# Taking the tokens-before product out of PSUM ahead of the next masking, and making the second-width slot ids in the up half

**Profiler page.** The page is one execution under the profiler, slowest core; times in us unless marked ns, Lnnn a source line. Parts: engine busy times, 40 slices in busy tenths (PEclk is TensorE's granted clock), DMA queues, the critical chain, the costliest instruction groups (busy, mean ns, idle before and its releaser), DMA issues.

```text
span 390.7 us, 8696 instructions
## 1 busy us (share of the span) xinstructions
PE 342.6 (88%) x2881; PEld 320.3 (82%) x2882; DVE 219.3 (56%) x475; ACT 169.9 (43%) x333; POOL 146.8 (38%) x140
## 2 busy tenths in 40 slices
PE   5997959789786669976999999999999999999990
PEld 2997858778752669976999999999999998999980
DVE  1445656563651527644565576667667667577740
ACT  2343304122221426453446555556556555556630
POOL 3644636574255300523044132422523523501314
PEclk9899969898999969999899999999999999999997
DMA  8766958697352958943164454645545545540101
GB/s 312 285 240 242 317 201 288 228 322 254 113 198 89 334 195 293 337 153 137 70 210 162 141 163 160 219 136 198 201 149 207 200 150 196 177 152 2 61 1 54
DMA packets 23350, 73.71 MB, mean 189 GB/s; under 512 B 5642, under 2 KB 5642, under 8 KB 23312
## 3 DMA queue, kind: packets, MB, share of 16 engines
q1 hardware_dynamic: 15696, 57.40, 41.8%
q0 software_dynamic: 7328, 14.81, 11.0%
q10 hardware_dynamic: 288, 1.05, 0.7%
HBM read 63.79 MB, written 19.19 MB: 212 GB/s over the span
## 4 chain that ended last, share of the span: by engine, by line
PE 82%; issue 9%; DMA 3%; DVE 2%; ACT 1%; POOL 1%; POOLq 1%; ACTq 0%; DVEq 0%
PE bank L556 19%; PE bank L560 17%; PE bank L558 17%; PE bank L486 5%; PE bank L452 5%; PE bank L435 5%; PE bank L473 5%; PE bank L463 3%; PE bank L543 3%; PE bank L548 2%; DMA kv_raw<-in_kv 2%; DVE w_lo L807 1%; DMA x_gat<-x_rows,fetch_row 1%; ACT w_hi L677 1%; DMA x_rows<-x_nat,row_of 1%
## 5 line engine op out<-in xcount | busy, mean ns | idle before, releaser
L556 PE MATMUL bank<-m_hi,w_hi 128*128 x512 | 157.2, 307 | 15.8 <-issue 11.3
L558 PE MATMUL bank<-m_hi,w_lo 128*128 x512 | 154.1, 301 | 0.0
L560 PE MATMUL bank<-m_lo,w_hi 128*128 x512 | 154.0, 301 | 0.0
L556 PEld LDWEIGHTS bank<-m_hi,w_hi 128*128 128x128 f32 x512 | 97.5, 191 | 20.9 <-issue 20.7
L807 DVE TENSOR_TENSOR w_lo<-w_raw,w_hi 128x512 fp32r<-128x512 f32 x128 | 88.6, 692 | 38.4 <-ACT w_hi L677 38.2
L558 PEld LDWEIGHTS bank<-m_hi,w_lo 128*128 128x128 f32 x512 | 97.6, 191 | 0.0
L560 PEld LDWEIGHTS bank<-m_lo,w_hi 128*128 128x128 f32 x512 | 97.5, 190 | 0.0
L677 ACT ACTIVATE w_hi<-w_raw 128x512 fp32r<-128x512 f32 x128 | 80.3, 627 | 20.6 <-PE bank L560 19.6
L363 POOL DMA_INDIRECT x_gat<-x_rows,fetch_row x24 | 27.6, 1149 | 96.0 <-DVE slot_gate L910 88.4
L948 DVE SCALAR_TENSOR_TENSOR m_lo<-bank,m_hi 128x384 fp32r<-128x384 f32 x64 | 35.7, 557 | 48.7 <-ACT m_hi L731 48.7
L731 ACT ACTIVATE m_hi<-bank 128x384 fp32r<-128x384 f32 x64 | 31.5, 492 | 59.8 <-PE bank L560 59.8
(11 more groups left out here) (78 smaller groups left out, 340.2 us busy)
## 6 DMA issues: line engine op xcount, KB each, us to landing
w_raw<-in_weights SPq DMA_DIRECT2D x64, 512.0 KB, 3.3
qk_raw<-in_qk SPq DMA_DIRECT2D x18, 512.0 KB, 5.4
kv_raw<-in_kv SPq DMA_DIRECT2D x17, 512.0 KB, 6.2
out<-zeros SPq DMA_DIRECT2D x8, 576.0 KB, 6.4
x_gat<-x_rows,fetch_row POOLq DMA_INDIRECT x40, 3.8
out<-y_nat,slot_id POOLq DMA_INDIRECT x40, 2.7
mask<-in_mask ACTq DMA_DIRECT2D x1, 512.0 KB, 4.8
kv_raw<-in_kv ACTq DMA_DIRECT2D x1, 512.0 KB, 7.2
```

What stands on the lines that cost most here:

```text
L556: pe.matmul(dst[:, 0:n], w_hi[slot][:, k, :], m_hi[:, row, cols].rearrange("p a n -> p (a n)"), start=(k == 0), stop=False)
L558: pe.matmul(dst[:, 0:n], w_lo[slot][:, k, :], m_hi[:, row, cols].rearrange("p a n -> p (a n)"), start=False, stop=False)
L560: last = pe.matmul(dst[:, 0:n], w_hi[slot][:, k, :], m_lo[:, row, cols].rearrange("p a n -> p (a n)"), start=False, stop=(k == DC - 1))
```

**Old kernel.**

| what | value |
| --- | --- |
| median of 3 runs | 392.9 us (391.08 to 393.96) |
| profiled execution | 392.57 us, span 390.7 us |
| busy PE / DVE / ACT / POOL | 342.6 / 219.3 / 169.9 / 146.8 us |
| granted TensorE clock, mean | 0.954 |
| PE busy in 20 to 60 us and in 60 to 100 us | 33.6 and 35.5 us of 40 |
| DMA share and rate in the same stretches | 0.69, 241 GB/s and 0.78, 277 GB/s |
| PE busy in 170 to 380 us | 202.6 us of 210 |

**Reference program.**

```python
scores = scale * np.matmul(q, k.transpose(0, 1, 3, 2))
ret = scores * Dmat[None]                 # Dmat = gamma_h ** (i - j) for i >= j, else 0
x = np.matmul(ret, v).transpose(0, 2, 1, 3).reshape(2304, 512)
logits = x @ w_gate
expert_idx = np.argmax(logits, axis=1)    # one expert of 8 for each token
gate_w = softmax(logits)[arange, expert_idx]
pos[i] = number of earlier tokens of the same expert; kept if pos[i] < capacity
h = relu(disp @ w1)                       # 512 -> 1024, per expert
y = h @ w2                                # 1024 -> 512
out[i] = gate_w[i] * y[expert_idx[i], pos[i]]
```

**Modification.** VectorE's multiplication by the one-hot choice becomes a function of its own, `take_before`, and stands before the masking of the next scores. For the last groups, the order of `weigh` and `place` is exchanged. The slot ids of the second width are made after the fourth product of the expert's up half and no longer at the end of the expert.

```diff
-            def place(r):
+            def take_before(r):
                 first, last = ROUTED[r]
                 dve.wait_ge(before_made, r + 1)
                 dve.tensor_tensor(mine[:, first:last, :], before_ps[r], onehot[:, first:last, :], ALU.mult
                                   ).then_inc(before_taken, 1)
+
+            def place(r):
+
+                first, last = ROUTED[r]
                 dve.wait_ge(before_taken, r + 1)
...
             for n in range(NCH):
                 copy_state(n)
+                for r, (first, last) in enumerate(ROUTED):
+                    if n == last + 1:
+                        take_before(r)
                 if n + 1 < NCH:
                     mask_scores(n + 1)
                 for r, (first, last) in enumerate(ROUTED):
                     if n == last:
                         pick_expert(r)
                         add_seen(r)
-                    if n == last + 1 or n == last == NCH - 1:
+                    if n == last + 1:
                         weigh(r)
                         place(r)
+                    if n == last == NCH - 1:
+                        take_before(r)
+                        place(r)
+                        weigh(r)
...
             pick_expert(len(ROUTED) - 1)
+            take_before(len(ROUTED) - 1)
+            place(len(ROUTED) - 1)
             weigh(len(ROUTED) - 1)
-            place(len(ROUTED) - 1)
...
                     split_lo(e * GROUPS + f + SLOTS)
-                    if f == DC - 1 and e > 0:
-                        scale_y1(e - 1)
+                    if f == DC - 1:
+                        if e > 0:
+                            scale_y1(e - 1)
+                        take_second_slots(e)
...
                         dve.sem_inc(xs_made, NA)
-                take_second_slots(e)
```

**Forecast.** TensorE was taken to set the first stage's pace, idling 12.9 us before the state product, and to be 96% busy between the two stretches. 392.9 - 8.5 (first stage) - 4.2 (end) = 380.2 us, range 375.5 to 386 us.

**Effect.** Faster: a run takes 5.1% less time than it did.

The changed kernel took 373.11 us as the median of 4 runs (371.97 to 376.35), the kernel before 393.43 us: a ratio of 0.949, 95% interval 0.941 to 0.958. Two later series of 6 runs each gave 378.14 us (372.44 to 381.67; ratio 0.961, 0.954 to 0.969) and 373.25 us (371.32 to 380.00; ratio 0.957, 0.951 to 0.963). The medians count every execution and the ratios leave slowed ones out, so a ratio can differ from the quotient of two medians.

A forecast was written before the change was run, and what follows sets the result against it.

The forecast's parts named there:

- The end: After the last expert: slot ids made in the up half let the main scatter start about 4.2 us earlier.
- The place and the freed bank: Before L452 in the first stage: the earlier read costs 0.15 us and frees the bank before TensorE finishes the scores.
- The step that failed: First stage: of TensorE's 12.9 us idle before the state product L452, 8.5 us were counted as gain.
- The discount for transfers: First stage: a faster TensorE meets transfers more often, DMA share already near 0.75, so only 8.5 of 12.9 us kept.
- The way to no gain that was named: Transfers return all 12.9 us; ids delay VectorE's splits about 0.5 us in eight experts, eating the end's 4.2 us: 393 us.
- The range: Whole kernel: 375.5 to 386 us around 380.2 us, with chance 0.94 of being faster by over 1%.

**Why the prediction was wrong.**

**The cause of what was measured.** The change gained 19 us in its profile because TensorE no longer waits for VectorE's read of a PSUM bank. That wait cost twice: its own length, and then the time in which TensorE ran at half clock behind it. Put in order for the profiled executions: TensorE's waits of 0.3 us and more ahead of the first product of the experts sum to 23.2 us before and 13.6 us after, 9.6 us less; that product came 16.5 us earlier, so most of the remaining 6.9 us are the same products run faster (TensorE's busy time in that stage fell by 6.0 us, its clock rose from 0.91 to 0.96). The split is that of one pair of profiles: two kernels with the read in its old place, and only the ids or the last groups' order changed, had their first product at 122.9 and 123.3 us and not at 127.9 us, with 10.3 and 11.3 us of waits before the state product where this one had 12.9 us. The end gave 3.6 us, and the experts took 0.8 us more.

**The place and the freed bank were right.** The forecast said that the read costs 0.15 us and releases the bank before the scores are done. It took 0.18 us and ran while the scores were made, and the waits before the state product fell from 12.9 to 0.7 us.

**The step that failed: the sum held the idle time and no clock.** It had 8.5 us for the first stage, which gave 16.5 us in the profile; 6.9 us of the 8.0 us that were missing are beyond the waits. Idle time on TensorE was counted as if nothing followed it. In the profile of the kernel before, behind a wait of 2.44 us, the next four groups of products took 5.1 us at a granted clock of 0.67; with the same wait filled by useless products of zeros they took 3.5 us at 1.00, 1.6 us less. In the kernel before, such stretches stand behind four of the five waits. The fill alone took the kernel from 390.4 to 383.9 us, ratio 0.988, though the five waits together became only 0.7 us shorter. The Trainium skill, TensorE: Matmul & The Clock Gate, section Part 1, says that the default state is throttled and activity releases the throttle, to one of only two rates; the rows of the kernel before agree as to the two levels: the granted share was 1.00 up to the third wait and 0.50 from 72 to 74 us behind it (2.4 and 1.2 GHz).

**The discount for transfers was somewhat too large.** The forecast let the transfers return 4.4 of the 12.9 us. All waits that grew, are new or were left over returned 3.3 us (9.6 us net), and only a part of that is by transfers: the waits for GpSimd's scaling of k, itself late by a transfer, went from 2.3 to 2.9 us, and a wait of 0.4 us for q and k is new, while the rate in the stage rose from 234 to 271 GB/s (DMA share 0.66 to 0.76). This step made the forecast 1.1 us too small. A DMA share near 0.75 was taken for a nearly full road; the changed kernel ran at 0.83 with 296 GB/s from 20 to 60 us, with TensorE busy for 39.35 of those 40 us.

**The end was nearly right.** 4.2 us were forecast, 3.6 us measured in the profile, 3.4 us between two kernels that differ only in the ids. Moving the ids in the last expert alone shortened the end as much (7.95 us against 11.6 us), so the ids of the seven other experts carry none of it. The way to no gain that was named, a delay of VectorE's splits by 0.5 us in each expert, did not show: the experts grew by 0.8 us in all, and with the ids alone moved by 0.4 us (251.6 beside 251.2 us).

**The range missed two series of three.** They gave medians of 373.1, 378.1 and 373.3 us against 375.5 to 386 us. The size of the gain is not one number, since the kernel before varies from 386 to 398 us, with mean clocks from 0.967 to 0.938, and the changed one from 371 to 382 us. Part of the latter is a second stall, in a profiled execution of 378.1 us span: two small VectorE operations held for 2.79 and 3.00 us while GpSimd scaled q and k, a wait of 4.4 us on TensorE, and half clock after it. With GpSimd's clearing moved to its idle start, 12 executions took 369.5 to 376.5 us, but on the one chip where both kernels ran the medians were alike (373.1 and 373.3 us). How often this stall occurs, and whether it accounts for every execution near 380 us, was not measured, since one execution of a series leaves a trace; that the clearing causes it is argued and not shown.

**What to carry to other kernels.**

Price an idle gap of TensorE by the gap and by the clock of the products behind it: compare the same products' durations behind a gap and elsewhere. A wait can be tested without being removed, by filling it with useless products; if the kernel gets faster, part of its price was the clock. When a PSUM bank is handed from one engine's small read to another engine's next product, put the small read ahead of the large work of its engine, and at the end of a kernel look for anything that stands ahead of the last store only because of its place in a queue.

**What the runs showed of the hardware.**

A gap does not always bring the clock down: behind the first group's wait of 2.0 us the eight state products (L452) took 1.13 us in the profile of the kernel before and 2.04 us in that of the kernel with the ids alone moved, whose first stage is the same. Behind the four waits of 1.53 us of the kernel with the read between masking and sums they took 1.13 us each, behind its wait of 1.85 us 2.05 us. With the waits filled six executions spread over 3.8 us (382.6 to 386.4), and 23 without over 10.6 us (386.1 to 396.8).

A VectorE operation of 24 elements in each partition, 0.18 us alone, took up to 3.00 us beside GpSimd. In both long cases of the profile of 378.1 us span it ended within 0.05 us of GpSimd's second multiplication in a row, and it did not get in between the two. Its record began before the first of them (57.39 beside 57.86 us, 60.65 beside 61.33 us), while GpSimd issued a store of rows. Held were a `tensor_scalar` (2.57 us, beside a multiplication and two memsets), a cast (0.64 us, beside a multiplication) and `tensor_tensor` with both inputs in SBUF. The Trainium skill, SBUF — State Buffer, section Who interferes with whom, says that `cast` and `tensor_scalar` can enter modes that use the port pair shared with GpSimd, and that `tensor_tensor` with both inputs in SBUF contends with GpSimd's reads; of the modes it says that whoever issues first has the pair for the whole instruction. The forms agree with the traces. The length and the order do not: the hold here lasted over two multiplications, and VectorE's operation had the earlier start, and the measurement decides.
